# Attention plus two routed layers on one core: the small parameters become one array that is loaded first, and TensorE's filler products are cut

## The chip, the cores and the metric

The kernel runs on one core of a Trainium2 chip. The metric is the device time in microseconds (us) of one execution, median of the runs. Beside it stands one profiled execution, whose trace gives the durations.

## The reference, cut to what matters

Inputs: q, k, v of shape (4, 8, 576, 64), a gain g_norm (64), and two layers of eight experts each over 2304 rows of 512 columns. Everything is float32.

```
kv  = einsum('bhsd,bhse->bhde', k, v)          # per batch and head, 64 x 64
out = einsum('bhsd,bhde->bhse', q, kv)
x   = out / sqrt(mean(out*out) + 1e-6) * g_norm    # per head
# layer 1: rows with x @ w_skip > 0 get x + p * (relu(x @ w1[e]) @ w2[e]), e = argmax(x @ w_gate)
# layer 2: out = p * (relu(x @ w1b[e]) @ w2b[e]), e = argmax(x @ w_gate2), capacity 576 rows per expert
```

The change touches only the attention stage and the loads ahead of it. The small parameters are g_norm, w_skip, and the two gate matrices w_gate and w_gate2.

## The kernel before, in words

Each engine runs its own instruction stream; semaphores join them.

**Loads.** SyncE (SP) issues, in this order and without a wait between them: keys and values of batch 0 in two halves (`load_kv`, L389), of batch 1, the queries of batches 0 and 1 in two pieces (`load_q`, L393), keys and values of batches 2 and 3, the queries of batches 2 and 3, and the first expert's w1 (L404). It then waits until all four batches' key-value products are done (`kv_done`) before it loads w2. The small parameters are loaded by six DMAs that ScalarE's queue issues (L617 to L623): two gate matrices and w_skip into `gates`, g_norm twice into `gcol` and once, broadcast to 128 partitions, into `g8`. All six raise one semaphore, `params`, and two places wait for the full count of 16 * 6: VectorE ahead of its first instruction (L802), and GpSimd ahead of the scaling of the first tile (L519).

**Attention on TensorE.** `keys_values(b)` (L1175) makes the products of keys and values of one batch. VectorE and ScalarE copy them to `kvx` (L811, L627). `turn_kv(b)` (L1186) transposes them, ScalarE copies to `kvt` (L634), `gate_columns(b)` (L1194) multiplies them with the gates scaled by the gain (`gw`, made by VectorE at L806), and VectorE appends these columns to `kvx` (L817). `outputs(t)` (L1209) then makes tile t of 18, of two batches at once, which needs batches 0 and 1 complete for tiles 0 to 8 and batches 2 and 3 for tiles 9 to 17. The pieces of batches 2 and 3 are placed behind tiles 2 to 7.

**Filler products.** `keep_warm(bank, n)` (L1161) issues n products of the identity with ones that nothing reads. There are 20 ahead of batch 0, 24 between batch 0's gate columns and batch 1's products (L1220), 3 behind each tile that has no piece of a later batch behind it (tiles 0, 1 and 8 to 16; L1234), and 30 behind the last. A product shows as two records in the trace.

**Per tile on the others.** ScalarE squares (L640) and takes roots (L645); VectorE sums the squares (L821), takes the reciprocal (L826), normalises (L831, L834) and, once in three tiles, sums the logits (L842); GpSimd multiplies with `g8` (L523); SP stores three tiles at a time (L445). VectorE's order is sums(t), then the normalising of t - 1. `outputs(t)` waits for `o_free` of tile t - 3. Then come the routing and the experts, whose code does not change.

Of the kernel before, what the change touches and what calls it, by code (L numbers as in the profile page):

```python
# [8 lines left out]
ALU = mybir.AluOpType  # L9
# [3 lines left out]
P = 128  # L13
# [3 lines left out]
BLOCK = 192  # L17


def build(nc, shape, q, k, v, g_norm, w_skip, w_gate, w1, w2, w_gate2, w1b, w2b, out):  # L20


    NB, NH, SEQ, HD = shape
    D = NH * HD
    N = NB * SEQ
    E, _, F = w1.shape
    KC, FC = D // P, F // P
# [6 lines left out]
    GH = 2 * E + 1  # L34
# [167 lines left out]
    def const(name, shape, dt=F32, p=P):  # L202
        n = 4
        for x in shape:
            n *= x
        end[0] += up32(n)
        return at(name, end[0] - up32(n), [p, *shape], dt)
# [6 lines left out]
    idm = const("idm", [NT])  # L214
    first_key, beyond = const("first_key", [E]), const("beyond", [E * L2.nt])
    blocks = const("blocks", [max(L1.region, L2.region) // BLOCK])
    gates = const("gates", [KC, GH])
    gw = const("gw", [PAIRS, GC])
    gcol = const("gcol", [1])
    eps = const("eps", [1])  # L220
    g8 = const("g8", [HD])
    none = const("none", [1], I32)


# [32 lines left out]
    with ctx:  # L257
        psum = ctx.enter_context(nc.psum_tensor("bank", [P, 8 * 512], F32))
        bank = [psum[:, n * 512:(n + 1) * 512] for n in range(8)]
# [17 lines left out]
        consts, params = sem("consts"), sem("params")  # L277
# [5 lines left out]
        normed, scaled = sem("normed"), sem("scaled")  # L283
# [101 lines left out]
        @block.sync  # L385
        def _(sp):
            def load_kv(b, pairs, landed):
                for tile, t in ((kin[b], k), (vin[b], v)):
                    sp.dma_start(tile[:, pairs, :], t[b][:, pairs, :]).then_inc(landed, 16)  # L389

            def load_q(u):
                for n, tiles in enumerate((slice(0, FIRST), slice(FIRST, J))):
                    sp.dma_start(qin[u][:, tiles, :, :], q[u][:, tiles, :, :]).then_inc(q_in[u][n], 16)  # L393

            def weights(L, t, e, split):

                if e == 0:
                    return t[0].rearrange(f"(c p) {split} -> p c {split}", p=P)
                i = sp.value_load(L.order[0:1, e:e + 1], min_val=0, max_val=E - 1)
                return t[bass.ds(i, 1)].rearrange(f"a (c p) {split} -> p (a c) {split}", p=P)  # L400

            def load_w1(L, e):
                u = (L.first + e) % 2
                sp.dma_start(w1raw[u][:], weights(L, L.w1, e, "f")).then_inc(w1_in[u], 16)  # L404

            def load_w2(L, e):
                u = (L.first + e) % 2
                sp.dma_start(w2raw[u][:], weights(L, L.w2, e, "d")).then_inc(w2_in[u], 16)

            overflow = Overflow(sp, "sp")  # L410

            def overflow_weights(L, e, m, n):
                sp.wait_ge(ov_out, (n + 1) * (16 * OT))
                sp.dma_start(ov_w1[:], L.w1[bass.ds(e, 1)].rearrange("a (c p) f -> p (a c) f", p=P)).then_inc(ov_w, 16)
                sp.dma_start(ov_w2[:], L.w2[bass.ds(e, 1)].rearrange("a (c p) d -> p (a c) d", p=P)).then_inc(ov_w, 16)

            load_kv(0, slice(0, PAIRS // 2), kv_first)
            load_kv(0, slice(PAIRS // 2, PAIRS), kv_in[0])
            load_kv(1, slice(0, PAIRS), kv_in[1])
            load_q(0)  # L420
            for b in range(2, NB):
                load_kv(b, slice(0, PAIRS), kv_in[b])
            load_q(1)
            load_w1(L1, 0)
            sp.wait_ge(kv_done, NB)
            load_w2(L1, 0)

            def store_weights(n):
                sp.wait_ge(weighted, n)
                cols = 2 if n == 1 else 1  # L430
                for a in range(NT // J):
                    sp.dma_start(token_rows(x_dram)[:, a, :, WCOL:WCOL + cols], weight[:, a * J:(a + 1) * J, 0:cols],
                                 allow_slow_non_contiguous=True).then_inc(w_out, 16)

            def second_weights(L):
                sp.wait_ge(known, 1 if L is L1 else 2)
                first = runs1[0] if L is L1 else runs2[0]
                sp.wait_ge(first.rows_in, first.landed)
                load_w1(L, 1)
                load_w2(L, 1)  # L440

            for n in range(NCH):
                t = n * CHUNK
                sp.wait_ge(scaled, t + CHUNK)
                sp.dma_start(token_rows(x_dram)[:, t // J, t % J:t % J + CHUNK, :], xa[:, t:t + CHUNK, :])\  # L445
                    .then_inc(x_out, 16)
            sp.wait_ge(x_out, 16 * NCH)
            store_weights(1)
            second_weights(L1)

            def prefetch(L, e):

                g = L.first + e
                nxt, i = (L, e + 2) if e + 2 < E else (L2, e + 2 - E)
                w1_split(sp, g)
                load_w1(nxt, i)
                w2_split(sp, g, FC - 1)
                load_w2(nxt, i)

            for e in range(E - 1):  # L460
                prefetch(L1, e)
            w1_split(sp, E - 1)
            w2_split(sp, E - 1, FC - 1)
            most = overflow.ask(L1)
            for w in range(2):
                sp.wait_ge(y_out[w], 16 * (early.r0 // 2))
            overflow.run(L1, overflow_weights, most)
            for a in range(NT // J):
                sp.dma_start(lgd[:, a * J:(a + 1) * J, :], token_rows(x_dram)[:, a, :, D:WCOL]).then_inc(lgd_in, 16)
            store_weights(2)  # L470
            second_weights(L2)
            for e in range(E - 2):
                prefetch(L2, e)
            most = overflow.ask(L2)
            for w in range(2):
                sp.wait_ge(y_out[w], 16 * ((LAST + 1 - w) // 2))
            overflow.run(L2, overflow_weights, most)

        @block.gpsimd
        def _(pool):  # L480
            G = nc.gpsimd
# [34 lines left out]
                    out=x_dram, out_offset=bass.IndirectOffsetOnAxis(ap=none[:], axis=0),  # L516
                    in_=xa[:, NT - 1, :], in_offset=None, bounds_check=N - 1, oob_is_err=False).then_inc(ov_out, 16)

            pool.wait_ge(params, 16 * 6)  # L519
            for t in range(NT):  # L520
                pool.wait_ge(normed, t + 1)
                row = xa[:, t, 0:D].rearrange("p (h d) -> p h d", h=NH)
                G.tensor_tensor(row, row, g8[:].unsqueeze(1).to_broadcast([P, NH, HD]), ALU.mult).then_inc(scaled, 1)  # L523

            def split_w1(g):
                for c in range(KC // 2):
# [87 lines left out]
        @block.scalar  # L614
        def _(act):
            A = nc.scalar
            act.dma_start(gates[:, :, 0:E], w_gate.rearrange("(c p) e -> p c e", p=P)).then_inc(params, 16)  # L617
            act.dma_start(gates[:, :, E], w_skip.rearrange("(c p) -> p c", p=P),
                          allow_slow_non_contiguous=True).then_inc(params, 16)
            act.dma_start(gates[:, :, E + 1:GH], w_gate2.rearrange("(c p) e -> p c e", p=P)).then_inc(params, 16)  # L620
            for a in range(2):
                act.dma_start(gcol[a * HD:(a + 1) * HD, :], g_norm.rearrange("(d a) -> d a", a=1)).then_inc(params, 16)
            act.dma_start(g8[:], g_norm.rearrange("(a d) -> a d", a=1).to_broadcast([P, HD])).then_inc(params, 16)  # L623

            def kv_low(b):
                act.wait_ge(kv_done, b + 1)
# [155 lines left out]
        def _(dve):  # L782
            V = nc.vector
# [15 lines left out]
            steps = Steps()  # L799


            dve.wait_ge(params, 16 * 6)  # L802
            dve.wait_ge(consts, 3)
            for a in range(2):
                half = slice(a * HD, (a + 1) * HD)
                V.tensor_scalar(gw[half, :, a * GH:(a + 1) * GH], gates[half, :, :], gcol[half, 0:1], None,  # L806
                                ALU.mult).then_inc(gw_sb, 1)

            def kv_high(b):
# [346 lines left out]
        def _(pe):  # L1156
            T = nc.tensor

            def keep_warm(ps, products):
                for _ in range(products):  # L1160
                    T.matmul(ps[:, 0:P], ident[:], ones[:], start=True, stop=True)  # L1161
# [55 lines left out]
            keys_values(0, high_pairs)  # L1217
            turn_kv(0)
            gate_columns(0)
            keep_warm(bank[5], 24)  # L1220
            keys_values(1, range(PAIRS))
            turn_kv(1)
            gate_columns(1)
            for t in range(NT):
                outputs(t)
                for b in range(2, NB):
                    if t == MADE[b - 2]:
                        keys_values(b, range(PAIRS))
                    if t == TURNED[b - 2]:
                        turn_kv(b)  # L1230
                    if t == GATED[b - 2]:
                        gate_columns(b)
                if t not in (*MADE, *TURNED, *GATED) and t + 1 < NT:
                    keep_warm(bank[4], 3)  # L1234
            keep_warm(bank[4], 30)

            def offsets(L):
# [231 lines left out]
            overflow.run(L2, overflow_products, overflow.ask(L2))  # L1469


_INS = ["q", "k", "v", "g_norm", "moe_w_skip", "moe_w_gate", "moe_w1", "moe_w2", "moe2_w_gate", "moe2_w1", "moe2_w2"]


# [25 lines left out]
```

## Time and profile before

| | us |
|---|---|
| median of 3 runs | 576.02 (574.98 to 576.98) |
| profiled execution, its time | 573.11 |
| its span | 571.4 |
| TensorE busy | 535.0 (94%) |
| VectorE busy | 335.0 (59%) |
| ScalarE busy | 268.4 (47%) |
| GpSimd busy | 165.2 (29%) |

The span is the time from the first to the last instruction of the trace; the execution's own time is 1.7 us longer. A share of busy time is a mean over stages; filler products count as busy.

### The profile page before, as it was taken

To read this page: it belongs to the slowest core of one execution; us is meant where nothing else is said; L and a number is where in the kernel's file an instruction comes from. 1 tells how busy PE (TensorE), PEld (TensorE's weight loads), DVE (VectorE), ACT (ScalarE), POOL (GpSimd) and SP (SyncE) were. 2 spreads that over 40 slices of the span, in tenths; PEclk is the share of its full clock that TensorE was granted. 3 is DMA by queue.
4 is the path that set the end of the run, shared out by engine and by line. 5 is a ranking of instruction groups with operands and counts; after the bars stand their busy time and mean duration, and the time that the engine had idled before them with its cause. 6 is when DMAs were issued, how large, how long until landed. Compare 5 with 4: busy or idle time off the path is not lost.

```text
span 571.4 us, 9689 instructions
## 1 busy us (share of the span) xinstructions
PE 535.0 (94%) x3686; PEld 480.3 (84%) x3687; DVE 335.0 (59%) x760; ACT 268.4 (47%) x597; POOL 165.2 (29%) x165
## 2 busy tenths in 40 slices
PE   6199999999999999999989999999999999999993
PEld 6188888899999999999877979899897979898882
DVE  0003889878688788788685565535362645546430
ACT  1002445186576577577530364535352555545420
POOL 6001463413624633643503023040221303031101
PEclk9678999899999999999978799999999999999997
DMA  8990453399558576761022976463636355511000
GB/s 305 417 417 8 141 237 116 92 387 340 177 221 292 181 254 243 249 234 51 20 27 53 376 286 205 166 230 136 211 80 248 101 175 200 170 40 42 13 20 16
DMA packets 42515, 102.47 MB, mean 179 GB/s; under 512 B 11579, under 2 KB 11579, under 8 KB 41440
## 3 DMA queue, kind: packets, MB, share of 16 engines
q1 hardware_dynamic: 34976, 86.24, 42.3%
q0 software_dynamic: 5600, 15.48, 8.3%
q8 instruction: 33, 0.54, 0.4%
q10 hardware_dynamic: 1888, 0.07, 0.2%
q14 instruction: 18, 0.15, 0.1%
HBM read 89.77 MB, written 13.59 MB: 181 GB/s over the span
## 4 chain that ended last, share of the span: by engine, by line
PE 83%; DMA 6%; DVE 5%; issue 2%; ACT 1%; POOL 1%; ACTq 1%; POOLq 0%; DVEq 0%
PE bank L1286 10%; PE bank L1304 7%; PE bank L1352 6%; PE bank L1354 6%; PE bank L1353 6%; PE bank L1290 6%; PE bank L1291 6%; PE bank L1292 6%; PE bank L1267 5%; PE bank L1288 4%; DMA g<-in_g_norm 4%; PE bank L1209 3%; PE bank L1321 3%; PE bank L1306 3%; PE bank L1161 3%; DMA rows<-x_dram,rows_of 3%
## 5 line engine op out<-in xcount | busy, mean ns | idle before, releaser
L1045 DVE TENSOR_TENSOR w2l<-w2raw,w2h 128x512 fp32r<-128x512 f32 x128 | 88.3, 690 | 31.1 <-ACT w2h L677 29.5
L1286 PE MATMUL bank<-xt,w1h 128*128 128x384 f32 (+5 forms) x320 | 91.7, 365 | 0.0
L1288 PE MATMUL bank<-xt,w1l 128*128 128x192 f32 (+5 forms) x320 | 79.6, 249 | 0.0
L677 ACT CAST w2h<-w2raw 128x512 fp32r<-128x512 f32 x128 | 78.2, 613 | 0.0
L559 POOL DMA_INDIRECT out_rows<-yrow,rows_of x23 | 24.5, 1066 | 178.2 <-ACT yrow L740 178.2
L1290 PE MATMUL bank<-xt,w1h 128*128 128x384 f32 (+6 forms) x224 | 69.3, 309 | 1.3 <-issue 1.3
L1304 PE MATMUL bank<-hx,w2h 128*128 128x384 f32 (+5 forms) x256 | 69.3, 353 | 0.1
L1291 PE MATMUL bank<-xt,w1h 128*128 128x384 f32 (+6 forms) x224 | 69.2, 309 | 0.0
L1292 PE MATMUL bank<-xt,w1l 128*128 128x384 f32 (+6 forms) x224 | 69.1, 308 | 0.0
L663 ACT CAST w1h<-w1raw 128x1024 fp32r<-128x1024 f32 x64 | 64.8, 1053 | 0.0
L1288 PEld LDWEIGHTS bank<-xt,w1l 128*128 128x128 f32 x320 | 63.6, 199 | 0.0
L528 POOL TENSOR_TENSOR w1l<-w1raw,w1h 128x1024 fp32r<-128x1024 f32 x16 | 38.9, 2452 | 83.9 <-ACT w1h L663 83.9
L1286 PEld LDWEIGHTS bank<-xt,w1h 128*128 128x128 f32 x320 | 62.7, 196 | 0.2
L1029 DVE TENSOR_TENSOR w1l<-w1raw,w1h 128x1024 fp32r<-128x1024 f32 x48 | 58.1, 1240 | 7.4 <-ACT w1h L663 7.4
L1306 PE MATMUL bank<-hx,w2l 128*128 128x192 f32 (+5 forms) x256 | 61.5, 240 | 0.0
L1352 PE MATMUL bank<-w2h,hx 128*128 128x512 f32 (+2 forms) x144 | 58.1, 403 | 0.0
L551 POOL DMA_INDIRECT rows<-x_dram,rows_of x39 | 44.9, 1150 | 44.2 <-DVE rows_of L935 33.0
L1354 PE MATMUL bank<-w2h,hx 128*128 128x512 f32 (+2 forms) x144 | 56.8, 394 | 0.0
L1353 PE MATMUL bank<-w2l,hx 128*128 128x512 f32 (+2 forms) x144 | 56.8, 394 | 0.0
L1306 PEld LDWEIGHTS bank<-hx,w2l 128*128 128x128 f32 x256 | 48.9, 191 | 0.0
L1161 PE MATMUL bank<-ones,ident 128*128 128x128 f32 x306 | 45.2, 311 | 3.7 <-POOL ident L486 3.7
L1304 PEld LDWEIGHTS bank<-hx,w2h 128*128 128x128 f32 x256 | 48.1, 188 | 0.4 <-DVE yt L1071 0.3
(174 smaller groups left out, 934.0 us busy)
## 6 DMA issues: line engine op xcount, KB each, us to landing
w1raw<-in_moe_w SPq DMA_DIRECT2D x16, 2048.0 KB, 9.3
w2raw<-in_moe_w SPq DMA_DIRECT2D x16, 2048.0 KB, 9.9
x_dram<-xa SPq DMA_DIRECT2D x6, 792.0 KB, 4.0
kin<-in_k SPq DMA_DIRECT2D x3, 1152.0 KB, 19.5
vin<-in_v SPq DMA_DIRECT2D x3, 1152.0 KB, 21.7
qin<-in_q SPq DMA_DIRECT2D x2, 1536.0 KB, 24.1
qin<-in_q SPq DMA_DIRECT2D x2, 768.0 KB, 20.9
kin<-in_k SPq DMA_DIRECT2D x2, 576.0 KB, 5.6
```

The lines of the kernel that those rows point to most:

```text
L677: A.copy(w2h[:, f, :], w2raw[g % 2][:, f, :]).then_inc(w2_hi, 1)
L1045: V.tensor_tensor(w2l[:, f, :], w2raw[g % 2][:, f, :], w2h[:, f, :].bitcast(F32), ALU.subtract)\
L1286: T.matmul(hidden[:, 0:2 * n].rearrange("p (s n) -> p s n", s=2), w1h[:, c, cols], xt[:, :, c, 0:n], start=(c == 0), stop=False)
L1288: last = T.matmul(ps, w1l[:, c, cols], xth[:, c, 0:n], start=False, stop=(c == KC - 1))
L1290: T.matmul(ps, w1h[:, c, cols], xth[:, c, 0:n], start=(c == 0), stop=False)
L1291: T.matmul(ps, w1h[:, c, cols], xtl[:, c, 0:n], start=False, stop=False)
L1292: last = T.matmul(ps, w1l[:, c, cols], xth[:, c, 0:n], start=False, stop=(c == KC - 1))
L1304: T.matmul(Y[d % 2][:, 0:2 * n].rearrange("p (s n) -> p s n", s=2), w2h[:, f, cols], ht[:, :, f, 0:n], start=(f == 0), stop=False)
L1306: last = T.matmul(Y[d % 2][:, 0:n], w2l[:, f, cols], hth[:, f, 0:n], start=False, stop=(f == FC - 1))
L1352: T.matmul(Y[r % 2][0:n, :], high, w2h[:, f, :], start=(f == 0), stop=False)
L1353: T.matmul(Y[r % 2][0:n, :], high, w2l[:, f, :], start=False, stop=False)
L1354: last = T.matmul(Y[r % 2][0:n, :], low, w2h[:, f, :], start=False, stop=(f == FC - 1))
```

## The change

The host lays the small parameters out as one array `by_row` of 128 rows of 133 floats: 4 x 17 gate columns, the gain of that partition, and the 64 gains. One DMA, issued by SP ahead of the first keys, loads it into `given`; `gates`, `gcol` and `g8` are slices of that tile. The six DMAs on ScalarE's queue are gone, and both waits ask for 16. On TensorE the 24 filler products ahead of batch 1 are gone, and 1 in place of 3 stands behind the tiles named above.

```diff
+    given = const("given", [KC * GH + 1 + HD])
+    gates = given[:, 0:KC * GH].rearrange("p (c g) -> p c g", c=KC)
+    gcol, g8 = given[:, KC * GH:KC * GH + 1], given[:, KC * GH + 1:KC * GH + 1 + HD]
@@ sync
+            sp.dma_start(given[:], by_row[:, :]).then_inc(params, 16)
             load_kv(0, slice(0, PAIRS // 2), kv_first)
@@ gpsimd
-            pool.wait_ge(params, 16 * 6)
+            pool.wait_ge(params, 16)
@@ scalar
-            act.dma_start(gates[:, :, 0:E], w_gate.rearrange("(c p) e -> p c e", p=P)).then_inc(params, 16)
-            act.dma_start(gates[:, :, E], w_skip.rearrange("(c p) -> p c", p=P),
-                          allow_slow_non_contiguous=True).then_inc(params, 16)
-            act.dma_start(gates[:, :, E + 1:GH], w_gate2.rearrange("(c p) e -> p c e", p=P)).then_inc(params, 16)
-            for a in range(2):
-                act.dma_start(gcol[a * HD:(a + 1) * HD, :], g_norm.rearrange("(d a) -> d a", a=1)).then_inc(params, 16)
-            act.dma_start(g8[:], g_norm.rearrange("(a d) -> a d", a=1).to_broadcast([P, HD])).then_inc(params, 16)
@@ vector
-            dve.wait_ge(params, 16 * 6)
+            dve.wait_ge(params, 16)
@@ tensor
             gate_columns(0)
-            keep_warm(bank[5], 24)
             keys_values(1, range(PAIRS))
...
                 if t not in (*MADE, *TURNED, *GATED) and t + 1 < NT:
-                    keep_warm(bank[4], 3)
+                    keep_warm(bank[4], 1)
@@ host
+    gates = np.concatenate([inputs["moe_w_gate"], inputs["moe_w_skip"][:, None], inputs["moe2_w_gate"]], axis=1)
+    gains = inputs["g_norm"]
+    by_pair["by_row"] = np.concatenate([gates.reshape(-1, P, gates.shape[1]).transpose(1, 0, 2).reshape(P, -1),
+                                        np.tile(gains, P // d)[:, None], np.tile(gains, (P, 1))], axis=1)
```

## Rows read from the trace of the kernel before

**Rows 1.** The chain that ended last, first 92 us: start, duration, engine and line.
```profile
4.01 20.30 DMA g<-in_g_norm
...
25.40 1.13 PE bank L1186 x4
...
27.19 1.92 PE bank L1194 x8
29.11 8.09 PE bank L1161 x48
37.20 3.53 PE bank L1175 x80
...
44.04 1.75 PE bank L1209 x16
45.79 1.58 PE bank L1161 x6
47.37 1.67 PE bank L1209 x16
49.05 0.87 PE bank L1161 x6
...
59.89 3.36 PE bank L1175 x80
...
71.97 1.25 PE bank L1209 x16
73.22 0.86 PE bank L1161 x6
```

**Rows 2.** Timeline of the first 48 us: PE, DVE and SP's DMA issues.
```profile
0.90 0.41 SPq L389 DMA_DIRECT2D kin<-in_k  x1
1.37 0.52 SPq L389 DMA_DIRECT2D vin<-in_v  x1
...
4.16 0.80 SPq L389 DMA_DIRECT2D vin<-in_v  x1
...
10.06 3.58 PE L1175 MATMUL bank<-vin,kin 128*64 128x64 f32 x80
...
24.34 0.54 DVE L806 TENSOR_SCALAR gw<-gates,gcol 64x68 f32<-64x68 f32 x2 [24.23 <-DMA g<-in_g_norm]
...
41.24 0.66 PE L1186 MATMUL bank<-ident,kvx 128*128 128x128 f32 x4 [0.53 <-DVE kvx L811]
...
42.57 1.08 PE L1194 MATMUL bank<-gw,kvt 128*128 128x34 f32 x8 [0.68 <-ACT kvt L634]
```

**Rows 3.** DMA issues between 4.1 and 4.9 us: KB each, us to landing.
```profile
vin<-in_v SPq DMA_DIRECT2D x1, 1152.0 KB, 13.3
```

**Rows 4.** DMA issues between 0.8 and 1.36 us.
```profile
kin<-in_k SPq DMA_DIRECT2D x1, 576.0 KB, 4.1
```

**Rows 5.** DMA issues between 7.7 and 8.2 us, batch 3.
```profile
vin<-in_v SPq DMA_DIRECT2D x1, 1152.0 KB, 26.2
```

**Rows 6.** DMA queue of ScalarE's six loads, first 140 us: packets, MB, share of 16 engines.
```profile
q10 hardware_dynamic: 1888, 0.07, 0.8%
```

**Rows 7.** TensorE in single microseconds: length, busy (records), granted clock, DMA share, GB/s.
```profile
17.00:18.00 1.00, 0.00 (x0) 0.74 1.10 452
...
34.00:35.00 1.00, 1.00 (x8) 0.72 1.07 455
...
43.00:44.00 1.00, 0.65 (x6) 1.00 0.13 49
44.00:45.00 1.00, 0.96 (x12) 0.90 0.04 16
...
48.00:49.00 1.00, 1.00 (x15) 0.90 0.00 0
```

**Rows 8.** DVE timeline, the three rows in tiles 8 to 17 with idle time before them.
```profile
71.77 0.69 DVE L821 TENSOR_REDUCE ms<-sq 128x8 f32<-128x512 f32 x1 [0.50 <-ACT sq L640]
...
78.17 0.69 DVE L821 TENSOR_REDUCE ms<-sq 128x8 f32<-128x512 f32 x1 [0.42 <-ACT sq L640]
...
84.54 0.69 DVE L821 TENSOR_REDUCE ms<-sq 128x8 f32<-128x512 f32 x1 [0.39 <-ACT sq L640]
```

More of the change, by code:

```diff
@@ L17, with build @@
 BLOCK = 192
-def build(nc, shape, q, k, v, g_norm, w_skip, w_gate, w1, w2, w_gate2, w1b, w2b, out):
+def build(nc, shape, q, k, v, by_row, w1, w2, w1b, w2b, out):
     NB, NH, SEQ, HD = shape
@@ L216, in build @@
     blocks = const("blocks", [max(L1.region, L2.region) // BLOCK])
-    gates = const("gates", [KC, GH])
+    given = const("given", [KC * GH + 1 + HD])
+    gates = given[:, 0:KC * GH].rearrange("p (c g) -> p c g", c=KC)
+    gcol, g8 = given[:, KC * GH:KC * GH + 1], given[:, KC * GH + 1:KC * GH + 1 + HD]
     gw = const("gw", [PAIRS, GC])
-    gcol = const("gcol", [1])
     eps = const("eps", [1])
-    g8 = const("g8", [HD])
     none = const("none", [1], I32)
@@ L522, in _ @@
                 row = xa[:, t, 0:D].rearrange("p (h d) -> p h d", h=NH)
-                G.tensor_tensor(row, row, g8[:].unsqueeze(1).to_broadcast([P, NH, HD]), ALU.mult).then_inc(scaled, 1)
+                G.tensor_tensor(row, row, g8.unsqueeze(1).to_broadcast([P, NH, HD]), ALU.mult).then_inc(scaled, 1)
             def split_w1(g):
@@ L805, in _ @@
                 half = slice(a * HD, (a + 1) * HD)
-                V.tensor_scalar(gw[half, :, a * GH:(a + 1) * GH], gates[half, :, :], gcol[half, 0:1], None,
+                V.tensor_scalar(gw[half, :, a * GH:(a + 1) * GH], gates[half, :, :], gcol[half, :], None,
                                 ALU.mult).then_inc(gw_sb, 1)
@@ L1469, in _ @@
             overflow.run(L2, overflow_products, overflow.ask(L2))
-_INS = ["q", "k", "v", "g_norm", "moe_w_skip", "moe_w_gate", "moe_w1", "moe_w2", "moe2_w_gate", "moe2_w1", "moe2_w2"]
+_INS = ["q", "k", "v", "by_row", "moe_w1", "moe_w2", "moe2_w1", "moe2_w2"]
 def kernel(**inputs):
```

## The prediction, made before the changed kernel had run
> **What bounds the kernel now.** I read the chain that ended last first, then the timeline of the first 48 us to see what each wait on it is for, then the landing of the loads, then TensorE's granted clock in single microseconds. The page says that TensorE is busy nearly all the time; in the first 44 us that tells little, for part of it is filler.
>
> The chain opens with one DMA: the broadcast of g_norm, issued at 4.01 us and landed 20.30 us later [rows 1]. VectorE waits for it 24.23 us, with its very first instruction, the scaled gates `gw` at 24.34 us [rows 2]. Queued behind `gw` on VectorE is the copy of batch 0's products, which is what the transposes at 25.40 us want. Batch 0's products themselves were done at 10.06 + 3.58 = 13.64 us [rows 2]. So 25.40 - 13.64 = 11.76 us pass in which TensorE waits for parameters only. Then come the transposes, a copy and the gate columns, until 29.11 us; then 8.09 us of filler (48 records, 24 products); then batch 1's products, 37.20 to 40.73 us; then the same small steps again; and tile 0 starts at 44.04 us [rows 1]. From there TensorE and, past tile 6, VectorE in turn set the pace to tile 17, and routing and experts follow in a chain of semaphores that holds no absolute time. What tile 0 gains, the end gains.
>
> **The parameters.** The six loads go (ScalarE issues them ahead of nothing that is wanted before batch 0's products are done) and one DMA of 128 x 133 x 4 bytes = 68 KB comes, first on SP's queue. Nothing is ahead of it. The trace has no such load; bounds: it can't be slower than the 576 KB of the first keys, 4.1 us after issue [rows 4], so it lands by 0.90 + 4.1 = 5.0 us, and at no time is it needed before 13.64 us. I take its wait as zero. Every load behind it starts one issue slot later, 1.37 - 0.90 = 0.47 us [rows 2], and behind 68 KB, 0.17 us at 400 GB/s, a little under the 452 that the queues moved [rows 7]. Against that, the 1888 small packets of the old loads held the DMA engines 0.8% of 140 us, 1.1 us [rows 6]; I credit half of it, for the rest was spent after batch 1 had landed. Batch 1's values landed at 4.16 + 13.3 = 17.5 us [rows 2, 3]; now at 17.5 + 0.47 + 0.17 - 0.5 = 17.6 us, bounds 17.0 and 18.1. Batch 0's products still start at 10.06 us, behind the 20 fillers that stay, and end at 13.64 us.
>
> The rows weigh a page's rule here. The Trainium skill, "DMA: Bandwidth & Descriptors", in its rules for kernel authors, says that spreading loads over the issuing engines saves only sequencer time, since all run on the same DMA engines. By that rule moving the parameters to SP would only cost the 0.47 us and gain nothing in itself; the trace disagrees as far as the place in line goes, since 32 KB issued at 4.01 us landed at 24.3 us [rows 1].
>
> **The 24 fillers ahead of batch 1.** Batch 0's small steps now follow its products at once. With the clock high they take as long as batch 1's did, 40.73 to 44.04 us, less the last copy: transposes end near 14.8 us, gate columns near 16.6 us [rows 2]. Then TensorE waits for batch 1's values to 17.6 us. This is the new wait, about 1 us, and it is on the path: without the landing the gain would be 1 us more.
>
> What the fillers bought is the clock. In the trace it fell to half at about 17.5 us after an idle stretch from 13.64 us, again at 44.8 us after the small steps of batch 1, where TensorE was partly busy, and rose at 34.6 us and 48.2 us under dense work [rows 7]. The new order has from 13.64 to 17.6 us only small steps and idle time, so I expect it to fall about when batch 1's products start. Their cost at half clock is in no row; bounds: the 3.36 us of later batches [rows 1], and twice that. I take half of the surplus, 1.7 us, because the clock should rise under these products as it did under the fillers. They end at 17.6 + 3.36 + 1.7 = 22.7 us. The small steps took 3.3 us at the high clock (40.73 to 44.04) and 25.40 to 29.11 plus a copy on each side, 4.6 us, at half [rows 1]; I take 3.3. Tile 0 starts at 26.0 us in place of 44.04: 18.0 us gained. Bounds: 17.0 + 3.36 + 3.3 = 23.7 us, a gain of 20.3; 18.1 + 6.7 + 4.6 = 29.4 us, a gain of 14.6. The fall of the clock under tiles 0 and 1 happened before as well (1.75 and 1.67 us against 1.25) and is no new cost.
>
> The Trainium skill, "TensorE: Matmul & The Clock Gate", section "Loop structure matters more than you think", says that long waits for a load between groups of matmuls bring the clock down to half. By that rule all of batch 1's products run at 1.2 GHz, 1.7 us more than my sum. The two falls in the trace agree that it falls; how soon it rises decides, and that is the first rival.
>
> **One filler in place of three.** Behind tiles 0 and 1 TensorE sets the pace; two thirds of 1.58 and 0.87 us go, 1.6 us [rows 1]. Bounds: 0.6 us twice at the high clock, so 1.2, and 1.6. Behind tiles 8 to 16 a tile took 1.25 + 0.86 = 2.11 us of TensorE; it will want 1.25 + 0.29 = 1.54. But VectorE needs (78.17 - 71.77 - 0.42) / 3 = 1.99 us a tile, so it becomes the bound, and only its idle time can be won: 0.50 + 0.42 + 0.39 = 1.3 us in all [rows 8]. Bounds 0 and 1.3; I take 1.3. The other 9 x 0.57 - 1.3 = 3.8 us of removed fillers turn into waits of TensorE for `o_free`.
>
> **What could be late next.** Batch 3's values land at 34 us, 26.2 after issue [rows 5]; its products stood at 59.89 us [rows 1] and move to about 40. The queries of batches 2 and 3 come next on the same queue and are wanted from tile 9, near 50 us. Neither binds. SP's w2 load and the stores follow `kv_done` and `scaled` and move along. GpSimd's scaling is one instruction a tile beside VectorE's four, and GpSimd is busy 29% of the span. All behind this costs the same, but for where a fall of the clock lands in routing and in the first expert: a fall that starts or ends in another place there I estimate at up to 1.5 us either way, as the 3.4 us at half from 44.8 to 48.2 us [rows 7] cost half their length.
>
> **Sum.** 18.0 + 1.6 + 1.3 = 20.9 us. The profiled execution took 573.11 us (span 571.4) and would take 552.2 us, span 550.5. The median of the runs is 2.9 us above it; from 576.02 us the sum gives 555.1 us, which I forecast. Its own range is 553 to 557.
>
> **Rivals.**
> - *The clock stays at half from batch 1's products through its small steps.* For: the stretch before them is thin, and what follows them, small steps, is thin again. Against: it rose under fillers that were no denser. Gain 14.6 + 1.2 + 1.3 = 17.1, time 559. Half of that price gives 557. Chance 0.25 for 557 to 561.5.
> - *The clock falls between tiles 8 and 17.* TensorE would be busy 1.54 of 1.99 us, 77%, against 100% before; it fell at 44.8 us with TensorE 65% busy in the last full microsecond before [rows 7]. At half a tile would want up to 2 x 1.25 + 0.53 = 3.0 us, 0.9 more than before, over nine tiles 8.0 lost in place of 1.3 gained: 576.0 - 19.6 + 8.0 = 564.4. Against: tiles are full-width products, and a TensorE that is late is dense again and gets its clock back. Chance 0.07.
> - *The change does not free VectorE: the one load lands as late as the old ones did.* Then small steps end at 29.11, batch 1 ends at 34.2, tile 0 starts at 37.5: gain 6.5 + 2.9, time 566.6. Against: nothing is queued ahead of it. Chance 0.03.
> - *Slower.* One mechanism: without fillers the clock stays at half through the whole attention. Its products from batch 1 on are 18 x 1.25 + 3 x 3.36 + 3 x 1.7 = 37.7 us at full clock; doubled, they give back the 21 us once 56% of them run at half, and all of them would end 588 to 593. Against: the rises at 34.6 and 48.2 us [rows 7]. Chance 0.02.
> - *Better than the sum:* full clock for batch 1 and the early landing, gain 23.2, time 552.8 and a little less by the phase of later falls. Chance 0.08 below 553.
>
> The forecast itself has 0.54, no change 0.01. The range 551.5 to 561.5 takes in the forecast, the first rival and most of the last: 0.85. Within 0.3% (1.7 us), which is about what a measurement tells from no change, I put 0.01, slower 0.02, faster 0.97.
>
> **What the profile after would show.** `gw` starts before 8 us; TensorE's wait at L1186 shrinks from 11.8 to about 0.5 us; a wait of about 1 us appears ahead of L1175 on the load of batch 1's values at 17 to 18 us; L1175 of batch 1 takes 3.4 to 6.7 us with the clock at 0.5 in part of it; tile 0 starts at 24 to 29 us; in tiles 8 to 16 TensorE waits for `o_free` (glt, L834) 0.4 us a tile at clock 1.0, and VectorE is busy nearly all the time. Wrong would be: a clock of 0.5 among those tiles, or a wait of VectorE for `given` past 13 us.

## The result, and the profile after

The changed kernel took 547.33 us (median of 4 runs, 545.81 to 556.35) against 575.75 us before (median of 4): ratio 0.9496, interval 0.9464 to 0.9527, a gain of 28.4 us. Medians and ranges, here and below, are of all executions, ratios and intervals of the means of the fast ones alone (within 1.5% of the kernel's fastest). The forecast was 555.1 us, a gain of 20.9, with a range from 551.5 to 561.5; the measured time is 7.8 us below the forecast and outside the range. The profiled execution took 546.69 us, its span is 545.0, so between the two profiled executions the gain is 26.4 us.

The first part of the profile's page and its clock line (PEclk: TensorE's granted clock in tenths of full speed, in 40 equal slices of the span), after the change:

```profile
span 545.0 us, 9500 instructions
...
PE 515.7 (95%) x3594; PEld 462.1 (85%) x3595; DVE 335.7 (62%) x760; ACT 267.8 (49%) x597; POOL 161.7 (30%) x165
...
PEclk9999997999999999999979999999999999999997
```

TensorE is busy for a larger share of a shorter span although 92 of its records are gone. The clock line has only two dips before the end, and none in the first six slices.

The chain that ended last, first 30 us, after the change: start, duration, engine and line.

```profile
3.74 7.17 PE bank L1156 x40
10.91 3.53 PE bank L1170 x80
...
15.01 0.67 PE bank L1181 x4
...
16.34 1.08 PE bank L1189 x8
17.42 3.53 PE bank L1170 x80
...
21.46 0.67 PE bank L1181 x4
...
24.27 1.32 PE bank L1204 x16
25.59 0.42 PE bank L1156 x2
26.01 1.26 PE bank L1204 x16
```

No DMA stands in it ahead of tile 0. Where [rows 1] have 20.30 us of load and 8.09 us of filler, batch 1's products (L1170) now start at 17.42 us, right behind batch 0's gate columns, with no wait, and tile 0 (L1204) starts at 24.27 us in place of 44.04. Both groups of transposes take 0.67 us and both groups of products 3.53: full clock throughout. Batch 0's own products start later than in [rows 2], in the same view of the timeline:

```profile
10.84 3.58 PE L1170 MATMUL bank<-vin,kin 128*64 128x64 f32 x80
```

In the timeline of VectorE the scaled gates no longer wait for a load:

```profile
4.00 1.49 DVE L801 TENSOR_SCALAR gw<-given 64x68 f32<-64x68 f32 x2 [3.90 <-POOL eps L491]
```

They wait for GpSimd's constants. The DMA view of the issues between 0.8 and 1.36 us and between 3.9 and 4.5 us has the landings (KB, us from issue):

```profile
given<-in_by_row SPq DMA_DIRECT2D x1, 66.5 KB, 1.8
...
vin<-in_v SPq DMA_DIRECT2D x1, 1152.0 KB, 11.5
```

The array landed at 0.90 + 1.8 = 2.7 us, and batch 1's values, issued at 3.99 us, at 15.5 us, 2.0 us earlier than in [rows 2, 3] and not later. Part of that is spread: with the six loads in place it landed at 16.0 to 17.2 us in four further profiles (`fillers_only` and three more of the kernel before, at the end), in the changed kernel at 15.3 to 15.5 us in three.

In the tiles the bound went to VectorE. TensorE's waits between 46 and 66 us of the kernel after, one row of the view of waits (us in total, times, longest), and its timeline at two tiles:

```profile
PE bank L1204 <- DVE glt L829: 3.5, 6, 0.9
```

```profile
53.92 1.32 PE L1204 MATMUL bank<-kvx,qin 128*64 128x162 f32 x16 [0.86 <-DVE glt L829]
...
60.21 1.32 PE L1204 MATMUL bank<-kvx,qin 128*64 128x162 f32 x16 [0.77 <-DVE glt L829]
```

From 53.92 to 60.21 us, three tiles, is 6.29 us where the kernel before took 6.37 to 6.40 [rows 8]. So VectorE had set nearly this pace before. Its waits, one in three tiles, did not go with the fillers:

```profile
49.54 0.69 DVE L816 TENSOR_REDUCE ms<-sq 128x8 f32<-128x512 f32 x1 [0.50 <-ACT sq L635]
...
55.91 0.69 DVE L816 TENSOR_REDUCE ms<-sq 128x8 f32<-128x512 f32 x1 [0.51 <-ACT sq L635]
...
62.21 0.69 DVE L816 TENSOR_REDUCE ms<-sq 128x8 f32<-128x512 f32 x1 [0.42 <-ACT sq L635]
```

They are 0.50, 0.51 and 0.42 us, before the change 0.50, 0.42 and 0.39 [rows 8]. What the tiles gained lies in the first two: tile 0 to tile 2 took 5.80 us before (44.04 to 49.84) and 3.34 after (24.27 to 27.61), 2.46 us less, of which 1.6 are fillers and 0.84 the two tiles themselves, which ran at full clock (1.75 + 1.67 us before, 1.32 + 1.26 after).

To see where the profiled gain lies, cut both spans at the start of routing, VectorE's `mx` (L872 before, L867 after). The last 9.0 us of each span are left out. Columns: us, TensorE busy (records), granted clock, DMA share, GB/s. First before, then after:

```profile
0.00:92.60 92.60, 74.52 (x851) 0.89 0.63 244
92.60:562.40 469.80, 460.45 (x2838) 0.97 0.50 170
```

```profile
0.00:70.20 70.20, 60.13 (x762) 1.00 0.81 322
70.20:536.00 465.80, 455.52 (x2835) 0.99 0.50 171
```

Of 26.4 us, 22.4 came ahead of routing (19.8 at tile 0, 2.6 in the tiles) and 4.0 behind it, where the code is the same and the granted clock was 0.97 and then 0.99.

### The profile page after: what moved, and what is told of

Its sections match the earlier page's. It is cut to its first block, busy times and chain, and to the rows that moved or that the text cites. A ratio compares the mean times of both kernels' runs of the same rounds, so it can differ in the third digit from the quotient of the medians.

```text
span 545.0 us, 9500 instructions
## 1 busy us (share of the span) xinstructions
PE 515.7 (95%) x3594; PEld 462.1 (85%) x3595; DVE 335.7 (62%) x760; ACT 267.8 (49%) x597; POOL 161.7 (30%) x165
## 4 chain that ended last, share of the span: by engine, by line
PE 86%; DVE 7%; issue 2%; DMA 1%; ACT 1%; POOL 1%; DVEq 0%; POOLq 0%
PE bank L1280 11%; PE bank L1298 8%; PE bank L1346 6%; PE bank L1348 6%; PE bank L1347 6%; PE bank L1284 6%; PE bank L1285 6%; PE bank L1286 6%; PE bank L1261 5%; PE bank L1282 5%; PE bank L1300 3%; PE bank L1315 3%; PE bank L1170 3%; PE bank L1204 2%; PE bank L1333 2%
## 5 line engine op out<-in xcount | busy, mean ns | idle before, releaser
L1040 DVE TENSOR_TENSOR w2l<-w2raw,w2h 128x512 fp32r<-128x512 f32 x128 | 88.1, 688 | 31.0 <-ACT w2h L672 29.6
L1280 PE MATMUL bank<-xt,w1h 128*128 128x384 f32 (+5 forms) x320 | 88.9, 358 | 0.0
L1282 PE MATMUL bank<-xt,w1l 128*128 128x192 f32 (+5 forms) x320 | 78.3, 245 | 0.0
L561 POOL DMA_INDIRECT out_rows<-yrow,rows_of x23 | 24.5, 1066 | 179.2 <-ACT yrow L735 179.2
L1282 PEld LDWEIGHTS bank<-xt,w1l 128*128 128x128 f32 x320 | 62.1, 194 | 0.0
L1280 PEld LDWEIGHTS bank<-xt,w1h 128*128 128x128 f32 x320 | 61.0, 191 | 0.1
L1034 DVE SCALAR_TENSOR_TENSOR hx<-bank,hx 128x256 fp32r<-128x256 f32 (+3 forms) x88 | 29.5, 366 | 29.6 <-ACT hx L677 29.4
```

The source lines that it names most:

```text
L1040: V.tensor_tensor(w2l[:, f, :], w2raw[g % 2][:, f, :], w2h[:, f, :].bitcast(F32), ALU.subtract)\
L1280: T.matmul(hidden[:, 0:2 * n].rearrange("p (s n) -> p s n", s=2), w1h[:, c, cols], xt[:, :, c, 0:n], start=(c == 0), stop=False)
L1282: last = T.matmul(ps, w1l[:, c, cols], xth[:, c, 0:n], start=False, stop=(c == KC - 1))
```

## Experiments

Three theories were to be told apart: the wait for parameters and the fillers' length are the gain; the fillers' effect on the clock is; the surplus over the forecast is a matter of where the clock falls in one execution. The time at half clock of an execution is worked out as 2 x (1 - mean granted clock) x span. The kernels of one group ran on one chip, each group beside the kernel before: `params_only`, `fillers_only`, `three_between` and `changed_again`; the next four, which had no changed kernel beside them; `changed_third` with the gap fillers and `none_between`; and three more profiles of the kernel before. The medians of the kernel before in the first three groups are 574.19, 574.73 and 574.17 us, so kernels of different groups can be set beside each other to about 1 us.

**One part alone.** `params_only` is the changed kernel with the fillers back:

```diff
             gate_columns(0)
+            keep_warm(bank[5], 24)
             keys_values(1, range(PAIRS))
...
-                    keep_warm(bank[4], 1)
+                    keep_warm(bank[4], 3)
```

> The one parameter array loaded first, all fillers kept (24 ahead of batch 1, 3 between tiles). Theory A (the wait for the parameters carries most of the gain, the fillers cost their own length): batch 0's small steps end at 17.4 us as in the changed kernel, 48 filler records at the high clock take 5.0 us, tile 0 starts near 29.3 us, 5.1 us after the changed kernel's 24.27; tiles cost 2.6 us more; about 555 us, that is 20.7 us under before. Rival B (the fillers hid a fall of the clock, so they cost less than their length): under 551 us. Rival C (the fillers run at half clock and cost 8.1 us as before): 558 us or more.

Measured: 552.89 us (551.92 to 554.21), before 574.19; ratio 0.9668 (0.9617 to 0.9719). Its chain:

```profile
17.54 5.44 PE bank L1156 x48
22.98 3.53 PE bank L1170 x80
...
29.82 2.43 PE bank L1204 x16
```

The same 48 records that took 8.09 us at half clock for most of their length [rows 1] take 5.44 at full. Theory A holds: the parameters alone give 21.3 us, and the fillers, once the wait is gone, cost 8.1 us up to routing (78.3 us against 70.2), 5.5 of them by tile 0. Tile 0 still met half clock (2.43 us against 1.32), so these fillers did not prevent a fall there.

`fillers_only` is the kernel before with both edits of fillers:

```diff
             gate_columns(0)
-            keep_warm(bank[5], 24)
             keys_values(1, range(PAIRS))
...
-                    keep_warm(bank[4], 3)
+                    keep_warm(bank[4], 1)
```

> The six parameter loads kept as before, fillers cut as in the change. Theory A: gw stays at 24.3 us, small steps at half clock end at 29.1, batch 1's products follow at once, at half clock for part; tile 0 starts at 35.8 to 37.5 in place of 44.04, tiles gain 2.6: 9 to 11 us under before, 565 to 567 us. With params_only this does not add up to the whole gain of 28.4 us by 0 to 2 us less, because the fillers cost 8.1 us at half clock and 5.0 at full. Rival B (without the fillers the clock stays at half through tiles): over 570 us.

Measured: 569.32 us (562.40 to 579.28), ratio 0.9898 (0.9851 to 0.9945): about half of what was expected. Its chain shows two sizes that no row of before had:

```profile
3.99 27.55 DMA g<-in_g_norm
...
34.41 1.92 PE bank L1194 x8
36.34 5.87 PE bank L1175 x80
...
42.71 1.13 PE bank L1186 x4
...
46.81 2.43 PE bank L1209 x16
49.24 0.73 PE bank L1161 x2
49.97 2.36 PE bank L1209 x16
```

At half clock batch 1's products take 5.87 us, 2.3 to 2.5 more than at full, and a tile 2.43, about twice. And g_norm landed at 31.5 us, not at 24.3. The late landing is not a result of the edit, as the profiles at the end show. Set beside these, tile 0 comes 3.9 us earlier and routing 4.3. The fillers that go took 7.5 us there (8.04, 7.69 and 6.80), but batch 1's products, now at half clock, give 2.3 back and the small steps behind them 1.3 (4.6 us in place of 3.3). The tiles gain 0.4 us in place of 2.6, with tiles 0 and 1 at half clock. This is what the fillers bought as long as TensorE waited for parameters. The two parts alone add up to 26.2 us where both together give 29.6 (`changed_again`, same chip): 3.4 us less, more than the 0 to 2 expected.

**Between tiles.** `three_between` puts the 3 back in the changed kernel, `none_between` takes the last one out:

```diff
-                    keep_warm(bank[4], 1)
+                    keep_warm(bank[4], 3)     # three_between
...
-                    keep_warm(bank[4], 1)
+                    pass                      # none_between
```

> The changed kernel with 3 fillers between tiles again. Theory A: VectorE's idle time returns (1.3 us) and tiles 0 and 1 cost 1.2 us: 2.5 us over the changed kernel, near 550 us, no change in how often the clock falls behind the tiles. Rival (the filler count between tiles changes nothing, VectorE sets the pace): within 0.5 us of the changed kernel.

Measured 550.27 us (548.27 to 553.54), beside `changed_again` at 544.63. The 5.6 us between the medians is more than the 2.5 expected. In the profiles, `mx` came 1.0 us later than in the profile after (71.2 us against 70.2), and its runs had on average 25.1 us at half clock against 19.1. Of that 1.0 us, 0.9 are in tiles 0 and 1 (tile 0 to tile 2: 4.25 us against 3.34), so the fillers of tiles 8 to 16 are worth some 0.1 us and not 1.3: theory A was wrong there. The rest of the 5.6 us was not separated from the clock.

> The changed kernel with no filler between tiles. Theory A (VectorE sets the pace from tile 6 on): only tiles 0 and 1 gain, 0.3 us each, and TensorE busy 1.25 of 1.99 us a tile (63%) still keeps the clock: within 1 us of the control. Rival (the one filler holds the clock up): falls among tiles 8 to 16, 3 us or more above.

Measured 546.43 us (545.66 to 551.66), beside `changed_third` at 547.54. Between 45 and 65 us of its profile:

```profile
45.00:65.00 20.00, 12.97 (x158) 10.12 (x153) 18.13 (x43) 8.05 (x20) 9.84 (x9) 1.00 0.60 229
```

TensorE is busy 12.97 of 20 us (first figure), VectorE 18.13 (third), and the clock stayed at 1.00. The last filler is not what keeps it there, and the median is within the 1 us or so that theory A allowed.

**The changed kernel itself.** `changed_again` and `changed_third` are the changed kernel, each beside other variants.

> The changed kernel once more, for the spread of its runs. Theory A (what came beyond the forecast lies in where the clock falls, which differs from run to run): times spread by several us and follow the mean granted clock, about half a us for each us at half clock; runs with a mean clock near 0.98 take 546 to 547, one near 0.96 takes 552 to 556. Rival (the extra is fixed, the same in every run): all runs within 1 us whatever their clock.

> The changed kernel, as control for the runs beside it. Over the runs so far the time is near 538 us plus 0.38 us for each us at half clock. Theory A: its runs lie on that line, half of them near 20 us at half clock (545 to 547) and some near 35 (551 to 553), because the stretch of small steps around batch 1 is on the edge of a fall. Rival: all at 544 to 546, and the higher times of array_on_scalar_queue came from its queue.

Measured 544.63 us (542.96 to 551.82; ratio 0.9519, 0.9460 to 0.9578) and 547.54 us (545.35 to 556.00; ratio 0.9539, 0.9478 to 0.9600). With the first 4 these are 16 executions, median 546.0. A straight line through them is 537.7 us + 0.41 x (us at half clock), correlation 0.98; the execution with the least time at half clock has 9.7 us of it and took 543.35 us, the one with the most 45.5 us and 556.35 us. The rival, a fixed time, is out. That is a correlation; only the profiled executions show where the falls lie, and these three have 14 to 21 us. Where the falls lie in the four with 34 to 46 us, and so whether batch 1 is "on the edge of a fall", is not shown.

**Queue and place in line.** `array_on_scalar_queue` moves the one load to ScalarE's queue; `six_loads_first_on_sp` keeps the six old loads but lets SP issue them ahead of the keys, with the fillers cut:

```diff
# array_on_scalar_queue, against the changed kernel
-            sp.dma_start(given[:], by_row[:, :]).then_inc(params, 16)
...
+            act.dma_start(given[:], by_row[:, :]).then_inc(params, 16)
# six_loads_first_on_sp, against the kernel before (fillers cut as in the change)
-            act.dma_start(gates[:, :, 0:E], w_gate.rearrange("(c p) e -> p c e", p=P)).then_inc(params, 16)
+            sp.dma_start(gates[:, :, 0:E], w_gate.rearrange("(c p) e -> p c e", p=P)).then_inc(params, 16)
...
             load_kv(0, slice(0, PAIRS // 2), kv_first)
```

> The changed kernel, but the one parameter array is issued by ScalarE as its first instruction, beside SP's keys, in place of ahead of them on SP's queue. Theory A (what mattered was the one short load in place of six with 1888 small packets, not which queue it is on): it lands by 6 us, well ahead of 14.5 us, and the time is within 2 us of the changed kernel (543 to 547). Rival (being ahead of the keys on SP's queue matters; on the other queue a small load starves beside the keys): gw past 14.6 us, and the time up by as much as it is late, 5 us or more.

Measured 550.57 us (544.71 to 552.96), ratio 0.9599 (0.9570 to 0.9628). The load landed 2.6 us after its issue and `gw` started at 4.01 us, as in the changed kernel, so the load did not starve: the rival is out, and it was not the queue by itself that held up the six loads. Theory A has the landing right and the time wrong. Its profiled execution took 544.71 us; four of the others had 34 to 37 us at half clock, and the six lie on the same line (537.7 + 0.38 x). Against the changed kernel's 546.0 the median is 4.5 us higher, but the executions overlap. That the queue does it was not shown; its products started 0.4 us earlier, and whether that tips the clock stays open.

> The six old parameter loads, issued by SP ahead of the keys, with the fillers cut as in the change; no array laid out by the host. Theory A (order alone would do, at the price of six issue slots): the six land before batch 0's products are done or shortly after, batch 1's values land 3 us later, tile 0 starts near 27.5 us, time 547 to 550. Rival (the many small packets are the trouble wherever they stand): gw past 20 us, time over 555.

Measured 559.84 us (553.78 to 560.67), ratio 0.9701 (0.9649 to 0.9753). Neither theory's number: `gw` started at 9.56 us, so the small packets do not hold the parameters when they are first. But batch 0's products had to wait twice for their own loads, and the clock fell:

```profile
9.56 0.54 DVE L806 TENSOR_SCALAR gw<-gates,gcol 64x68 f32<-64x68 f32 x2 [9.45 <-DMA g<-in_g_norm]
...
12.49 1.82 PE L1175 MATMUL bank<-vin,kin 128*64 128x64 f32 x40 [1.54 <-DMA vin<-in_v]
...
15.65 2.90 PE L1175 MATMUL bank<-vin,kin 128*64 128x64 f32 x40 [1.34 <-DMA vin<-in_v]
```

Tile 0 started at 33.3 us. With the fillers cut in both, the old layout loaded first gains 14.9 us where the one array gains 27 to 30.

**The clock around batch 1.** `eight_fillers_at_start` cuts the fillers ahead of batch 0:

```diff
-            keep_warm(bank[4], 20)
+            keep_warm(bank[4], 8)
```

> The changed kernel with 8 in place of 20 fillers ahead of batch 0. In the profile after, batch 0's products began at 10.84 us behind the fillers though their loads had landed. Theory A (the landing of batch 1's values near 17 us is just behind the small steps, so it takes over as the bound): batch 0's products start near 8 us, batch 1's at 16.8 to 17.3 us, gain at most 0.6 us, and at half clock for part it may lose 1 to 3 us. Rival (fillers at the start bound it, the loads do not): batch 1's products start near 15 us, gain 2.5 us.

Measured 553.26 us (546.23 to 555.48), ratio 0.9573 (0.9520 to 0.9627), 5.7 to 8.6 us above the medians of the changed kernel (547.33, 544.63 and 547.54), though one execution took 546.23. These are the steps that I had forecast for the change, each larger: a wait of 1.92 us where I had about 1, products of 5.91 us where I had 5.1, tile 0 at 27.5 where I had 26.0. Its timeline and, in the same stretch, its windows (us, busy, clock):

```profile
7.45 2.43 PE L1170 MATMUL bank<-vin,kin 128*64 128x64 f32 x40
...
16.95 5.91 PE L1170 MATMUL bank<-vin,kin 128*64 128x64 f32 x80 [1.92 <-DMA vin<-in_v]
...
27.50 2.43 PE L1204 MATMUL bank<-kvx,qin 128*64 128x162 f32 x16 [0.39 <-DVE kvx L812]
```

```profile
15.00:17.00 2.00, 0.08 (x3) 0.71 1.04 419
17.00:20.00 3.00, 3.00 (x42) 0.50 1.01 432
```

Batch 0 ends 2.4 us earlier, TensorE waits 1.92 us for batch 1's values, the clock falls, and tile 0 comes 3.2 us later than with 20 fillers. Tiles 0 and 1 run at half clock too, and routing comes 5.7 us later (75.9 us against 70.2). Against the rival, batch 1's products did not start near 15 us: the load bounds them. The values landed at 16.9 us here, 1.4 to 1.6 us after the changed kernel's, and that made the wait longer; one profile can't say whether the edit did it. Theory A has the start right and its loss of 1 to 3 us is too small. The 20 fillers at the start fill time in which the values of batch 1 are still coming. That the clock holds because the gap is gone is read from where it falls: in nine profiles of kernels with the array, the 20 fillers at the start and no 24 ahead of batch 1 it does not fall before tile 0, in this one it does.

`gap_fillers` adds 10 products in the remaining gaps, `gap_fillers_none_between` takes the one between tiles out as well:

```diff
             keys_values(0, high_pairs)
+            keep_warm(bank[5], 2)
             turn_kv(0)
+            keep_warm(bank[5], 2)
             gate_columns(0)
+            keep_warm(bank[5], 1)
             keys_values(1, range(PAIRS))
+            keep_warm(bank[4], 2)
             turn_kv(1)
+            keep_warm(bank[4], 2)
             gate_columns(1)
+            keep_warm(bank[4], 1)
```

> The changed kernel with 10 filler products placed only in TensorE's idle gaps of the small steps of batches 0 and 1 (2 ahead of each turn, 2 ahead of each gate columns, 1 behind). Theory A (the clock in the attention decides the spread): at full clock they fit in gaps of 0.6, 0.68 and 0.39 us and cost under 0.5 us; the clock does not fall before tile 0, no run has over 25 us at half clock, median 543 to 546, 0 to 3 us under the control. Rival (falls come whatever fills the gaps, the products delay the small steps): median 1 us or more above the control.

> Both edits together. Theory A: like gap_fillers within 1 us. Rival: falls among the tiles as in none_between's rival.

Measured 548.56 us (544.72 to 552.19) and 546.99 us (545.10 to 548.15, and one execution of 700.09), beside the control's 547.54. Tile 0 starts where it did (24.5 and 24.9 us). Theory A missed: three of `gap_fillers`' executions had over 25 us at half clock, and its median lies 1.0 us above the control, where the rival put it. The two kernels lie 1.6 us apart, not within 1. None of these executions but the last-named had over 29 us at half clock, where three of the changed kernel's 16 had over 40; in six each that is a hint and no more. The medians show no gain; `none_between`, 1.1 us under its control, is no clear gain either, so no version shown to be better than the changed kernel came out.

`fillers_at_layer_switch` was meant to cover the idle time ahead of the early tile's down products:

```diff
+            keep_warm(HID[1], 10)
             early_soon(0, range(0, 2))
```

> The changed kernel with 10 more fillers right ahead of the first down products of the early tile, where TensorE sat idle 2.4 us (wait on VectorE's hx) before the clock fell at 271 us. Theory A (what came beyond the forecast and what spreads the runs are falls of the clock at the layer switch): with the gap covered the clock stays high there, the half-clock time from 265 to 290 us goes from 6.8 us to 0 to 3.4, the median is 1 to 3 us lower than the changed kernel's and no run is over 549. Rival (the falls come from the products themselves, or the spread has another source): same median within 1 us, and outliers stay.

Measured 548.10 us (545.47 to 554.65), ratio 0.9576 (0.9524 to 0.9629): no gain. The products did not go where I wanted them:

```profile
269.65 2.50 PE L1156 MATMUL bank<-ones,ident 128*128 128x128 f32 x20 [2.45 <-issue]
```

The idle time stands ahead of them, where the engine reads the overflow count, so they came on top. In this execution the clock did stay up at the switch (no half clock from 265 to 288 us), as theory A had it, and fell at 289 us instead. The line of its executions is 540.0 + 0.43 x, some 2 us above the changed kernel's, about the 2.50 us of the products themselves, and one execution took 554.65 us: the rival's outliers stayed.

**Two sizes of the kernel before.** Three more profiles of the unchanged kernel.

> The kernel before, profiled again. Theory A (the parameters' landing differs from run to run, and the first profile caught an early one): g_norm lands at 24 to 32 us, and the profiled time moves with it. Theory B (the 4.0 us that the changed kernel gained behind routing are falls of the clock that differ from run to run): half-clock time from 95 to 560 us differs from the first profile's 23.8 us, and is at or under 17 us in at least one of three looks. Rival (both are fixed): 24.3 us and 23.8 us each time.

> A second execution of the kernel before: as in before_look1, g_norm lands between 24 and 32 us by theory A, and by theory B the half-clock time from 95 to 560 us is not 23.8 us each time.

> A third execution of the kernel before: as in before_look1, g_norm lands between 24 and 32 us by theory A, and by theory B the half-clock time from 95 to 560 us is not 23.8 us each time.

They took 577.45, 575.67 and 573.46 us. `before_look1`'s chain and its two windows, cut at `mx`:

```profile
4.19 27.31 DMA g<-in_g_norm
...
32.58 1.13 PE bank L1186 x4
...
36.29 8.04 PE bank L1161 x48
44.33 3.53 PE bank L1175 x80
...
51.17 1.82 PE bank L1209 x16
```

```profile
0.00:99.70 99.70, 74.55 (x850) 0.86 0.58 227
99.70:566.70 467.00, 456.23 (x2838) 0.99 0.49 171
```

The gain landed at 31.5 us in all three (4.19 + 27.31, 4.00 + 27.50, 4.16 + 27.36), as in `fillers_only`; tile 0 started at 51.2, 50.8 and 50.1 us, and routing at 99.7, 99.3 and 99.9.

What the late landing is made of can be read from the DMA queues (packets, MB, share of the 16 engines). Queue q1 is SP's, q10 is ScalarE's with the six small loads. Between 8 and 20 us, first in `before_look1`, then in the first profile of the kernel before:

```profile
q1 hardware_dynamic: 635, 4.80, 97.7%
q10 hardware_dynamic: 635, 0.01, 3.0%
...
q1 hardware_dynamic: 689, 4.86, 98.1%
q10 hardware_dynamic: 608, 0.03, 3.2%
```

Both queues move the same number of packets, in the other late profiles too (633 and 633, 640 and 640, 627 and 627): for each small packet one of SP's goes, which has 7.6 KB on average. So what a small load waits for beside large ones is its number of packets, not its bytes. By 8 us 782 to 811 of the 1888 small packets were through in the four late profiles and 1203 in the early one. The remaining difference, some 400 packets at 635 in 12 us, is an estimate of 7.6 us, and the landings lie 7.2 us apart. The one array on the same queue (`array_on_scalar_queue`) is 144 packets, and landed in 2.6 us.

Behind `mx` they took 467.0, 465.1 and 462.9 us. The three profiled executions of the changed kernel have routing at 70.2, 70.4 and 70.3 us, and behind it 465.8, 462.6 and 464.9 us. So the change takes 29.3 us (99.6 to 70.3, means) ahead of routing, and behind it nothing, within the spread of either. (The last 9.0 us are left out here too.) Theory B holds: from 95 to 560 us the three had 13.7, 13.7 and 3.4 us at half clock. Theory A holds in that the first profile caught an early landing, but the profiled time did not move with it: the one that took 573.46 us had the late landing as well. All three ran on one chip, so they do not show that the landing differs between executions on one chip. The times in the first group hint at it: two executions of the kernel before with 40.7 and 41.2 us at half clock took 567.31 and 573.99 us.

## Why the prediction was wrong, by its own steps

- **The size of the wait for the parameters.** This is the step that failed most. I took it as 11.76 us, from one profile. That execution was the early one of four: in three others, and in `fillers_only`, the last parameter landed 7.2 us later, which makes the wait about 19 us. The chain was read right and the sum made right on a duration that varies. Tile 0 stood at 50.7 us, not at 44.04: 6.7 of the 8.4 us by which the profiles' gain of 29.3 us exceeds the 20.9 forecast. That I reckoned from the median, 2.9 us above the profiled time, did not mend this; the two times differed by the clock behind routing as well.
- **The array lands early and costs nothing.** Right: 2.7 us, `gw` at 4.0. My reason was the place in line, and that was not it: on ScalarE's queue, beside the keys, the array landed 2.6 us after its issue; the six loads were late by their 1888 packets. The credit for these packets was too small: I had batch 1's values at 17.6 us, they landed at 15.5 (16.9 in `eight_fillers_at_start`). I gave half, as if the rest came after batch 1's landing, but by 18 us 1777 of the 1888 packets had gone in the first profile.
- **Batch 0's products end at 13.64 us, TensorE then waits about 1 us for batch 1.** Wrong. Behind the 20 fillers batch 0's products started at 10.84 us in place of 10.06 [rows 2] and ended at 14.4 us, the small steps ended at 17.4, and the values were there at 15.5: no wait was left.
- **The clock falls about when batch 1's products start.** This is the second step that failed. It did not fall there in the three profiled executions of the changed kernel. My 1.7 us for it were a term too much: 26.0 us forecast for tile 0, 24.27 measured. The mechanism exists, `eight_fillers_at_start` shows it with the clock at 0.50, and the price is 2.3 to 2.5 us for the products, inside my bounds. The rule of the Trainium skill that I set beside this step, on long waits for a load between groups of matmuls ("TensorE: Matmul & The Clock Gate", "Loop structure matters more than you think"), agrees with that trace (clock 0.50 behind a wait of 1.92 us at L1170); in the changed kernel the load had landed and there was no such wait.
- **One filler in place of three: 1.6 + 1.3 us.** The sum came near (2.6 us between tile 0 and `mx`), by luck. The 1.6 us are right. The 1.3 us of VectorE's idle time did not come: its three waits are as long after the change, and tiles 8 to 16 gave 0.1 to 0.2 us. In their place came 0.84 us that I had left out, tiles 0 and 1 at full clock. Right is that VectorE sets the pace and that the removed fillers turn into TensorE's waits for `o_free`, 3.5 us in all at full clock where I had 3.8. The rival of a fall among the tiles didn't come, not even with no filler.
- **Behind routing nothing but 1.5 us either way.** The two profiled executions differ by 4.0 us there, the four profiles of the kernel before by up to 6.9 (469.8 to 462.9). The estimate was mis-sized; the 4.0 us are no gain of the change.

The sum, corrected: 26.3 us at tile 0 (50.7 to 24.4, means of three profiles each) and 3.0 us from there to routing make 29.3 us; the medians gave 28.4, 29.6 and 26.6 us in the three sets of runs of the changed kernel.

## What to carry to other kernels

A wait for a load that shares the DMA engines with megabytes of others is not a constant: take its length from several profiles before you price its removal. The total time won't warn you, for 573.11 us came with the early landing and 573.46 us with the late one. Look at the packets of each queue: small packets went one for one with large ones, so the number of packets sets how late a small load is. Put small parameters into one array with few, long rows: 66.5 KB landed in 1.8 us, where six small loads beside the keys took until 24 or 31 us and six small loads ahead of the keys held back the keys. Price filler products anew when the wait beside them goes: the 24 gave back 3.6 of their 7.5 us while TensorE waited for parameters, cost all of their length once it did not, and taking out 12 of the 20 at the start opened a wait for a load and brought routing 5.7 us later in its profile.

## What the runs showed of the hardware

- In the changed kernel 0.41 us of time go with each us at half clock. From 95 to 560 us the profiles have 3.4 to 23.9 us at half clock, mostly at the start of the first expert, at the switch of layers and at the start of the second layer, and its place moved from one execution to the next with the code unchanged.
- Two queues that share the 16 DMA engines moved packets one for one from 8 to 20 us (635 and 635), though SP's had 7.6 KB on average there and ScalarE's 37 bytes (0.07 MB in 1888 packets).
- g_norm landed at either 24.3 or 31.5 us, nothing between, in five profiles. The early one had 262 small packets through by 4 us, the others 81 to 97; why it had this start was not found.
- One execution of `gap_fillers_none_between` had a mean granted clock of 0.653 and took 700.09 us, beside five of 545.10 to 548.15. Its cause is unknown. The median of 546.99 us has it in; without it the median is 546.70.
